# Tile 0 turned by TensorE instead of VectorE and DMA, in the prologue of an attention and two-MLP kernel

### What is the reference?

```python
B, C, Hh, Ww = (2, 128, 384, 32); n_tokens, d_model, d_ff = (24960, 128, 2048)
kv_pool = kv.reshape(B, H // r, r, W // r, r, C).mean(axis=(2, 4))        # r = 4
k = v = kv_pool.reshape(B, -1, C) @ w_sr                                  # 768 keys
s = scale * (q @ k.transpose(0, 2, 1)); s = s - s.max(-1, keepdims=True)
a = np.exp(s); a /= a.sum(-1, keepdims=True) + 1e-09
x = (a @ v).reshape(B * S, D)
h = x @ w_in;  y1 = (h * (1.0 / (1.0 + np.exp(-1.702 * h)))) @ w_out      # first MLP
h = np.maximum(y1 @ w_in2, 0.0);  y2 = (h * h) @ w_out2                   # second MLP
```

### What does the change do?

Only the prologue is written anew. Steps of the loops are the same apart from the counts that their waits compare with, and from where the register instructions for those counts stand.

1. Tile 0 is no longer turned by `turn` and `move`. TensorE transposes each subtile of `probs` in six blocks of 128 by 128 (`early_turn`, against an identity `eye` that is loaded into `x_full`), into `h_bank[0]` and the `sums` bank in turn. ScalarE takes the hi part from PSUM (`split_early_hi`), VectorE the lo part (`split_early_lo`). The 16 DMAs of `move` for tile 0 go, eight from SP's queue and eight from ACT's. `y1_bank` and `yx_bank` become halves of one tensor `sums`.
2. Products that nobody reads (`keep_busy`): 6 of them ahead of the projections, 12 behind the second and 12 behind the fourth, each of 128 by 128 in plain fp32.
3. The early scores use other banks and are woven in otherwise: score 0,2 to 1,1 between the transposes, 1,3, 2,0 and 2,1 behind the values of tile 0, and 2,2 and 2,3 inside pairs 0 and 1 of `first_half(-1)`.
4. `w_sr` is the first DMA of ACT's queue. Queries of tile 1 are split into `in_hi[0]`, `in_lo[0]` (`q_parts`), so they needn't wait for tile 0's scores. SP loads queries 1 ahead of all weights and the first eight chunks of weights only once nine chunks are pooled.
5. In `first_half(-1)` ScalarE makes `act_hi` of pairs 1, 3 and 5 (`EARLY_HI`). `in_lo[1]` of tile 0 goes from GpSimd to VectorE. GpSimd splits 4 chunks of weights before the queries of tile 2 and 12 behind them; before it was 2, 3, and then 11 behind the queries of tile 2.

```diff
+        early_bank = (1, 2, 1, 2, 1, 2, 0, 1, 2, 1, 2, 2)
+        early_free = (0, 0, 1, 2, 3, 4, 0, 5, 6, 8, 9, 11)
+        early_scores = [score_view((h_bank[0], h_bank[1], s_bank)[n]) for n in early_bank]
+        early_turned = [h_bank[0][:, 0:KEYS], sums[:, 0:KEYS]]
+        kv_bank = ((h_bank[0][:, 0:512], h_bank[0][:, 512:1024], y1_bank),
...
             for n in range(0, KV_CHUNKS, 2):
                 load_kv(0, n, n, kv_slot[n])
-            for n in range(4):
+            load_q(1)
+            sp.wait_ge(pooled_done, 3 * KV_CHUNKS // 4)
+            for n in range(8):
                 load_w(n)
-            load_q(1)
-            for n in range(4, 8):
-                load_w(n)
-            move_turned(0, (0, 1))
+            spread_inv(0)
+            fetch_inv(0)
             load_q(2)
-            for n in range(8, 14):
+            for n in range(8, 13):
                 load_w(n)
             load_q(3)
-            load_w(14)
-            load_w(15)
+            for n in range(13, W_CHUNKS):
+                load_w(n)
             move_turned(1)
             move_turned(2)
...
+            def keep_busy(count):
+
+                for n in range(count):
+                    nc.tensor.matmul(s_bank[:, 384:512], w_sr_sb[:, :], w_sr_sb[:, :], start=True, stop=True)
+
+            keep_busy(6)
             for u in range(KV_UNITS):
                 project_unit(0, u)
+                if u == 1 or u == 3:
+                    keep_busy(12)
...
+            def early_turn(j):
+
+                pe.wait_ge(exp_done, j + 1)
+                if j == 0:
+                    pe.wait_ge(eye_in, 16)
+                positive(pe, early_lo_done, j - 1)
+                for c in range(KC):
+                    last = nc.tensor.transpose(early_turned[j % 2][:, 128 * c:128 * c + 128],
+                                               probs[:, j, 128 * c:128 * c + 128], eye_sb)
+                last.then_inc(early_turned_done, 1)
+
+            early_score(0, 0)
+            early_score(0, 1)
+            for j in range(SUB):
+                early_score((j + 2) // SUB, (j + 2) % SUB)
+                early_turn(j)
+            early_score(1, 2)
             for c in range(KC):
                 value(0, c, 0)
-            early_score(2, 3)
-            pe.wait_ge(exp_done, 3 * SUB - 1)
+            early_score(1, 3)
+            early_score(2, 0)
+            early_score(2, 1)
...
+                if (p, e) == (0, 0):
+                    pe.wait_ge(exp_done, 2 * SUB - 1)
+                if (p, e) == (0, 2):
+                    early_score(2, 2)
+                    pe.wait_ge(exp_done, 2 * SUB + 2)
+                if (p, e) == (1, 2):
+                    early_score(2, 3)
...
+            def split_early_hi(j):
+                act.wait_ge(early_turned_done, j + 1)
+                nc.scalar.activation(of_subtile(pt_hi, j), early_turned[j % 2].rearrange(
+                    "k (c i u) -> k c i u", c=KC, i=GROUPS), ACT.Copy).then_inc(early_hi_done, 1)
...
+            act.dma_start(w_sr_sb[:, :], w_sr).then_inc(w_sr_in, 16)
             for n in range(1, KV_CHUNKS, 2):
                 act.dma_start(kv_slot[n], kv_t[:, n * KV_CHUNK:(n + 1) * KV_CHUNK]).then_inc(kv_in[n], 16)
                 if n == 5:
-                    act.dma_start(w_sr_sb[:, :], w_sr).then_inc(w_sr_in, 16)
                     act.dma_start(q_raw[:, :], q_t[:, 0:TOK]).then_inc(q_in, 16)
...
+            split_q_hi(1)
+
+            def early_exp(a, j):
+                exp(a, j, early_scores[SUB * a + j])
+
+            early_exp(0, 0)
+            early_exp(0, 1)
+            split_early_hi(0)
+            early_exp(0, 2)
+            split_early_hi(1)
+            early_exp(0, 3)
+            split_early_hi(2)
+            split_early_hi(3)
+            early_exp(1, 0)
+            split_q_hi(2)
+            early_exp(1, 1)
+            early_exp(1, 2)
+            split_x_hi(0, 0, 1)
+            early_exp(1, 3)
             for j in range(SUB):
-                if j == 2:
-                    split_x_hi(0, 0, 1)
-                exp(2, j, early_scores[(SUB * 2 + j) % 3])
+                early_exp(2, j)
             first_half(-1, 0, None)
...
+            def split_early_lo(j):
+                dve.wait_ge(early_hi_done, j + 1)
+                nc.vector.tensor_tensor(of_subtile(pt_lo, j), early_turned[j % 2].rearrange(
+                    "k (c i u) -> k c i u", c=KC, i=GROUPS), of_subtile(pt_hi, j).bitcast(F32),
+                    ALU.subtract).then_inc(early_lo_done, 1)
...
-            kv_lo_behind = {4: (0,), 5: (1,), 8: (2,), 9: (3,), 11: (4, 5)}
+            kv_lo_behind = {5: (0,), 6: (1,), 9: (2,), 10: (3,), 11: (4, 5)}
...
+            def early_max(a, j):
+                row_max(a, j, early_scores[SUB * a + j])
+
+            early_max(0, 0)
+            early_max(0, 1)
+            early_max(0, 2)
+            split_early_lo(0)
+            early_max(0, 3)
+            split_early_lo(1)
+            early_max(1, 0)
+            split_early_lo(2)
             invert(0)
-            for j in range(SUB):
-                row_max(1, j, early_scores[(SUB + j) % 3])
-            invert(1)
-            for j in range(3):
-                row_max(2, j, early_scores[(2 * SUB + j) % 3])
-            for c in range(0, KC, 2):
-                split_pt_lo(0, c)
+            split_early_lo(3)
+            early_max(1, 1)
+            early_max(1, 2)
             turn(1, 0)
             turn(1, 1)
             scale_x(0)
             turn(1, 2)
+            split_x_lo(0, 1)
+            early_max(1, 3)
+            early_max(2, 0)
             turn(1, 3)
-            row_max(2, 3, early_scores[(2 * SUB + 3) % 3])
+            early_max(2, 1)
+            invert(1)
+            early_max(2, 2)
+            early_max(2, 3)
             first_half(-1, None, None)
...
             split_q_lo(0)
-            split_w(0)
-            split_w(1)
             split_q_lo(1)
-            for n in range(2, 5):
+            for n in range(4):
                 split_w(n)
             split_q_lo(2)
-            for n in range(5, 10):
-                split_w(n)
-            split_x_lo(0, 1)
-            for n in range(10, W_CHUNKS):
+            for n in range(4, W_CHUNKS):
                 split_w(n)
             split_q_lo(3)
             split_x_lo(1, 0)
```

More of the change, by code:

```diff
@@ L51, with attention_mlp_mlp @@
 MOVES = 16 * GROUPS * GROUPS
[L54 removed]
+def attention_mlp_mlp(nc: bass.Bass, q_t, kv_t, w_sr, w_all, eye, inv_row, y_t):
     ctx = ExitStack()
@@ L105, in attention_mlp_mlp, with q_parts @@
         in_lo = [sb(f"in_lo{m}", [C, TOK], F32R) for m in range(2)]
+        def q_parts(a):
+            if isinstance(a, int) and a == 1:
+                return in_hi[0], in_lo[0]
+            return q_hi, q_lo
         relu = sb("relu", [128, 2, 1024])
@@ L454, in split_q_hi @@
                 act.wait_ge(q_in, 16 * (a + 1))
-                positive(act, scores_done, SUB * a)
-                nc.scalar.activation(q_hi[:, :], q_raw[:, :], ACT.Copy).then_inc(q_hi_done, 1)
+                if isinstance(a, int) and a < 3:
+                    positive(act, scores_done, SUB * (a - 1))
+                else:
+                    act.wait_ge(scores_done, SUB * a)
+                nc.scalar.activation(q_parts(a)[0][:, :], q_raw[:, :], ACT.Copy).then_inc(q_hi_done, 1)
             def kv_hi(batch, u):
```

120 lines of the change are left out of this document (60 added, 60 removed).

### What does the profiler show before the change?

How to read it: one execution, slowest core, us unless ns; L and a number is a source line. 1 busy time by engine, 2 the same in 40 slices (tenths; PEclk the granted TensorE clock), 3 DMA queues, 4 the chain that set the end, 5 groups by cost and what they waited for, 6 DMA issues and landing times.

```text
span 2604.2 us, 34712 instructions
## 1 busy us (share of the span) xinstructions
PE 2529.6 (97%) x11268; PEld 2114.7 (81%) x11268; DVE 2153.4 (83%) x2292; ACT 1717.7 (66%) x1976; POOL 166.8 (6%) x132
## 2 busy tenths in 40 slices
PE   3799999999999999999999999999999999999999
PEld 3588888888888888888888888888888888888887
DVE  5678988888788888888788878887888888888876
ACT  2366776677666767676677666676667667766666
POOL 3300000000000000000000000000000000000000
PEclk8899999999999999999999999999999999999999
DMA  7221223222521222112112242224221311131110
GB/s 206 50 56 45 45 51 82 45 44 52 75 51 37 37 59 50 36 36 56 54 37 36 44 65 36 36 42 65 38 36 36 67 42 36 37 69 39 33 33 13
DMA packets 211766, 130.73 MB, mean 50 GB/s; under 512 B 40592, under 2 KB 188176, under 8 KB 211728
## 3 DMA queue, kind: packets, MB, share of 16 engines
q1 hardware_dynamic: 208912, 125.99, 25.4%
q10 hardware_dynamic: 2816, 4.26, 0.7%
HBM read 42.01 MB, written 12.68 MB: 21 GB/s over the span
## 4 chain that ended last, share of the span: by engine, by line
PE 84%; SPq 5%; DVE 3%; DMA 3%; ACT 2%; issue 2%; ACTq 0%; DVEq 0%; POOL 0%
PE h_bank L277 12%; PE h_bank L279 12%; PE h_bank L278 11%; PE yx_bank L277 9%; PE yx_bank L279 8%; PE yx_bank L278 8%; PE y_bank L279 6%; PE y_bank L277 5%; PE y_bank L278 5%; SPq L196 5%; PE s_bank L277 2%; PE s_bank L278 2%; PE s_bank L279 2%; DMA pt_lo<-turned 2%; DVE pt_lo L651 1%
## 5 line engine op out<-in xcount | busy, mean ns | idle before, releaser
L664 DVE TENSOR_TENSOR act_lo<-act_full,act_hi 128x1024 fp32r<-128x1024 f32 x768 | 1013.9, 1320 | 26.4
L671 DVE CAST act_hi<-act_full 128x1024 fp32r<-128x1024 f32 x768 | 553.6, 721 | 215.2 <-ACT act_full L507 125.3
L496 ACT ACTIVATE act_full<-h_bank 128x1024 f32<-128x1024 f32 x384 | 394.5, 1028 | 409.4 <-PE h_bank L279 365.3
L277 PE MATMUL h_bank<-in_hi,w_hi 128*128 128x512 f32 x1536 | 600.9, 391 | 5.4 <-issue 2.6
L279 PE MATMUL h_bank<-in_lo,w_hi 128*128 128x512 f32 x1536 | 599.0, 390 | 0.0
L278 PE MATMUL h_bank<-in_hi,w_lo 128*128 128x512 f32 x1536 | 598.8, 390 | 0.0
L502 ACT ACTIVATE relu<-h_bank 128x1024 f32<-128x1024 f32 x384 | 392.9, 1023 | 142.1 <-PE h_bank L279 139.7
L507 ACT ACTIVATE act_full<-relu 128x1024 f32<-128x1024 f32 x384 | 407.4, 1061 | 10.8
L277 PEld LDWEIGHTS h_bank<-in_hi,w_hi 128*128 128x128 f32 x1536 | 289.1, 188 | 61.5 <-issue 2.9
L279 PEld LDWEIGHTS h_bank<-in_lo,w_hi 128*128 128x128 f32 x1536 | 289.0, 188 | 61.1
L278 PEld LDWEIGHTS h_bank<-in_hi,w_lo 128*128 128x128 f32 x1536 | 289.4, 188 | 55.4
(11 more groups left out here) (81 smaller groups left out, 2702.3 us busy)
## 6 DMA issues: line engine op xcount, KB each, us to landing
pt_lo<-turned SPq DMA_DIRECT2D x760, 96.0 KB
inv_b<-inv_row SPq DMA_DIRECT2D x48, 256.0 KB, 4.4
y_t<-w_raw SPq DMA_DIRECT2D x48, 256.0 KB, 4.2
q_raw<-q_t SPq DMA_DIRECT2D x47, 256.0 KB, 4.1
kv_late<-kv_t SPq DMA_DIRECT2D x12, 512.0 KB, 4.9
relu<-w_all SPq DMA_DIRECT2D x8, 256.0 KB, 8.5
probs<-kv_t SPq DMA_DIRECT2D x2, 512.0 KB, 10.5
turned<-kv_t ACTq DMA_DIRECT2D x2, 512.0 KB, 15.1
```

The costliest lines, as they stand in the source:

```text
L277: nc.tensor.matmul(out, w_parts[0], m_parts[0], start=start, stop=False)
L496: nc.scalar.activation(act_full[:, p % 2, :], h_bank[p % 2][:, :], ACT.Gelu_apprx_sigmoid)\
L664: nc.vector.tensor_tensor(act_lo[p % 4][:, :], act_full[:, p % 2, :], act_hi[p % 4][:, :].bitcast(F32), ALU.subtract).then_inc(act_split, 1)
L671: nc.vector.tensor_copy(act_hi[p % 4][:, :], act_full[:, p % 2, :]).then_inc(act_hi_done, 1)
```

### What were the times without the change?

| | us |
|---|---|
| median of the runs (three) | 2601.28 |
| the profiled execution | 2605.96 |
| its span, first to last instruction | 2604.2 |
| TensorE busy | 2529.6 (97%) |
| VectorE busy | 2153.4 (83%) |
| ScalarE busy | 1717.7 (66%) |
| GpSimd busy | 166.8 (6%) |
| mean granted TensorE clock | 0.991 |

### Did it help?

Run time stayed within half a per cent, down by 0.46%.

The changed kernel takes 2589.69 us (median of 5 runs, 2588.37 to 2591.68), the kernel before 2601.28 us beside it (5 runs, 2601.26 to 2603.03): a ratio of 0.9954, 95% interval 0.9941 to 0.9967, or 11.6 us less. The forecast was 2587 with a range of 2580 to 2597. The profiled execution took 2590.11 us (span 2588.3), 15.9 us under that of before; the profiled execution of before stood 4.7 us above its median, so the medians are the better measure.

A forecast was written before the change was run, and what follows sets the result against it. Loops bounded by TensorE's own work, so only the prologue, held by tile 2's queries behind the sums' write, could gain: 13.2 - 0.3 + 1.3 = 14.2 us off the 2601.3 median gives 2587, range 2580 to 2597.

The forecast's parts named there:

- First score: Prologue, start of the first score: 23 us, not 27.43, from earlier projections and twelve poolings summed back to back.
- Inverted sums: Prologue, tile 0: inverted sums ready 13 us after the first score, at 36 on the clock, not 38.64.
- The write: Prologue, 2 KB of tile 0's inverted sums to memory: 8.2 us without the moves, bounds 4.9 and 10.2.
- the rival of 4.9 us: Prologue: the sums' write, alone on the queues, takes about 4.9 us; 3.3 us more gain, 2583.7; 14%.
- To the first activation: Prologue, from tile 2's queries at 49.65 to the MLP's first activation at 68.8, before 77.97; gain so far 9.2 us.
- To the values of tile 1: Prologue, first activation to values of tile 1: start at 82.9, not 96.10, with fewer slowed pairs; 13.2 us gained.
- Behind them: After the values of tile 1: a cast costs 0.3 us, 1.3 us of low-clock loss is taken back; sum 14.2.
- The loops: Steady state: bounded by TensorE's own work, left unchanged; different register order costed at 0 within 1 us.
- Rival (a): Prologue: the low clock holds through tile 0's transposes, 7 us later at the sums and everywhere after; 2594; 12%.
- Rival (c): Prologue, MLP pairs: GpSimd's twelve late weight chunks slow every pair as before; 2590 to 2591.5; 9%.
- (d): Prologue: TensorE stays at 1.2 GHz from the first score until iteration 0, costing 18.1 us; 2605; 4%.
- (e): Prologue still waits for the old place, or the loops' register order costs 0.1 us a tile; 2597 to 2602; 6%.

The follow-up runs named there:

- e3: Kernel before the change, with only the load of tile 2's queries issued ahead of tile 0's inverted sums and moves; 2611.41 us, ratio 0.9970 to the kernel before.
- e6: Changed kernel with tile 2's queries first and later scores, maxima and exponentials put before tile 0's output; 2604.92 us, ratio 0.9900 to the kernel before.
- e1: Changed kernel with the load of tile 2's queries ahead of both transfers of tile 0's inverted sums; 2601.92 us, ratio 0.9932 to the kernel before.
- e2: Changed kernel without any of the 30 products that nobody reads; 2607.85 us, ratio 0.9957 to the kernel before.
- e4: Changed kernel with EARLY_HI empty, so VectorE casts pairs 1, 3 and 5 itself; 2606.87 us, ratio 0.9953 to the kernel before.
- e9: Kernel before the change, with the 16 moves issued ahead of the inverted sums' write in every tile but tile 0; 2588.69 us, ratio 0.9848.
- e12: Changed kernel with the 16 moves issued before the inverted sums' write from tile 1 on, a repeat on another chip; 2583.33 us, ratio 0.9831.
- e5: Changed kernel run again unaltered on another chip; 2615.98 us, ratio 0.9942 to the kernel before.
- group 3: Third set of runs, on one chip with the kernel before beside them, which took 2628.07 us there (7 runs).
- e10: Changed kernel with the moves issued before the sums' write and without the 30 unread products; 2582.38 us, ratio 0.9827 to the kernel before.
- e7: Changed kernel with the 16 moves issued before the inverted sums' write for all tiles from 1 on; 2583.21 us, ratio 0.9817 to the kernel before.

### Why was the prediction right, and where it was not?

- **The bound was the right one.** The queries of tile 2 behind the write of the sums, named as what holds back the gain of the transposes, are the 13.42 us in which ScalarE stands; e3 gains 6.8 us by moving that transfer in the old kernel alone, e6 11.1 us by filling the wait in the new one.
- **First score: 24.68 for 23.** The step summed twelve poolings back to back; two waits for chunks (1.54 and 1.14 us) were left out. `w_sr` stands ahead of chunk 1 in the queue now, which was in the change and which I cost at nothing. The queries stand ahead of chunk 7 in both kernels; before, the stop of 3.71 us had given that chunk time to land.
- **Inverted sums: ready at 36.01 for 36,** though 11.3 us behind the score and not 13: the transposes took 0.57 to 0.78 us for 1.3. That the two errors cancel is luck.
- **The write: 7.85 us for 8.2,** and the rival of 4.9 us is out: no run had it under 7.85. With the queries ahead of it, it took 10.26 in e1, where e2 and e4 on the same chip have 8.40 and 8.69; in the seven runs that left its place in the queue as it is, 8.40 to 9.18. The queries behind it took 6.67 us (6.84 to 7.20 in those seven); I had carried over 5.35 from the write's landing to theirs, and it was 7.06.
- **To the first activation: 20.3 us from the queries for 19.15.** Score 2,1 was put at the low clock, as it came. Pair 0 I had put beside the chain, but its matmuls stand between that score and score 2,2 on TensorE: six at 0.43 us from 60.04 to 62.60, at the low clock.
- **To the values of tile 1: 14.3 us for 14.1.** GpSimd at 78.35 for 77.5, since its last chunks slowed to 1.6 to 2.15 us as VectorE came to its casts.
- **Behind them: the 1.3 us of clock taken back did not come.** From there to `y1` it was 29.53 us, before 29.37. The clock was 0.50 behind the stop of 3.71 us as it was behind the one of 8.29. So 14.2 became 10.4 at `y1`.
- **The loops: "0 within 1 us" failed as a statement on what bounds them.** For the register order it holds once the moves go first (e9, e12). But I read the earlier trace rows, 8.9 us of TensorE's waits, as the whole of what the landing of the moves costs; moving it out of the way brought 32.8 us on the chip of e5 and 39.4 us from the kernel before in group 3. In the very trace that the forecast read, the loops behind the second `y1` took 14.4 us more than e9's, and the changed kernel's took 5.4 us less than those of before. TensorE's waits did not show that; ScalarE's 60.8 us of waits for the moves did, and I had passed over that line because TensorE's was small.
- **The number was in part luck.** In the traces the gain was 10.4 us at the first `y1` and 15.8 at the last, by the medians 11.6 at the end. The forecast of 14.2 has 3.8 us of prologue too much, and in its place came a gain in the loops that it had put at nothing.
- **Rival (a), low clock in the transposes, is out,** and with it the rule weighed there. From 29 to 37 us, scores and transposes in turn, the granted clock is 1.00 in all eleven traces with transposes, also in e1, e2, e6 and e10, whose scores began at the low clock. The Trainium skill, "TensorE: Matmul & The Clock Gate", Part 4 on PE-mode transpose, says that the full clock doesn't engage for transposes; the trace doesn't bear that out for sets of six between scores (its rows name them MATMUL and don't tell the mode). No run here has transposes alone. Rival (c) is out by the 78.35 of GpSimd, (d) by the clock of 1.00 from the first score to 36 us, and (e) by the values of tile 1 at 85.52 and, for its second half, by e9 and e12.

### What carries over to other kernels?

When a wait is removed, price what ends right behind it: here the queries, the read-back of the sums and the last maxima ended within a few microseconds of each other, and only work moved into the gap (e6) turned it into time. Read the waits of the engine ahead of the bound, and not those of the bound alone: 8.9 us of waits of TensorE hid 14 us of loss, and the order of a few issues on one queue (e7) was worth twice the change on the same chip. Issue first what is ready first: the 16 moves stood 5 us behind a write of 2 KB whose input came later than theirs.

### What did the runs show of the hardware?

- A write of 512 single floats to memory took 7.85 to 9.18 us in the prologue with nothing ahead of it, 10.22 (before) and 11.14 (e9) with moves behind it and 10.26 with 256 KB of queries ahead of it (e1), and 9.1 and 9.2 in the loops of e7 and e12. That is longer than 256 KB of queries (4.95 to 7.20).
- 16 moves of 96 KB took 10.3 to 10.4 us to be issued in most tiles of all traces, whether the write stood ahead of them or not; single tiles behind the write took up to 16.59 (e5).
- The kernel before took 2601, 2618, 2628 and 2632 us where it was timed, the last three on chips 3, 5 and 9; with the moves first the changed kernel took 2583.3 and 2583.2 on chips 5 and 9.
- Transposes of 128 by 128 between scores start 0.11 us apart, at a granted clock of 1.00.
- In all fourteen traces tile 22 takes 56.08 us or more, where most tiles of e12 take 52.02. In e12 TensorE has 18 matmuls more there, the six projections of the second batch's keys and values (L317 and L323), and one wait of 1.5 us for them.
